# Opening of a fused attention and MLP kernel: second filler per attention, diagonals and clearing moved, last unit's copies reordered

## The edit

TensorE: behind each attention of the first seven units there is a filler (256 columns), one more at unit 1, and at units 7 and 8 a filler of 512 and 256 columns takes the place behind the scores where no attention follows. ScalarE: the decay diagonals of the first half and the clearing of the padded values are done before the first diagonal is copied, the second half's diagonals at unit 0 rather than unit 1; at the last unit (8) padded values and the part of x are made before its state and its high copies, which were first. For unit 8 VectorE's picks no longer wait for ScalarE's high copies; the copies wait for the picks, as in the units before it.

```diff
--- before.py
+++ after.py
@@ -660,7 +660,7 @@
 
 
                 dve.wait_ge(score_done, v + 1)
-                if v < FIRST - 1:
+                if v < FIRST:
                     dve.wait_ge(fill_done, v + 1)
                     reached(dve, state_done, v)
                 else:
@@ -1011,7 +1011,8 @@
             def first_tile():
 
                 slot_before, slot_behind = {3: 1, 7: 2}, {1: 0}
-                act.wait_ge(s_masks, 2)
+                decay_diagonals(0)
+                clear(result[:, 1:3, 0:2 * KT * HALF], zero_padded)
                 for v in range(FIRST):
                     c, x = divmod(v, PER_CHUNK)
                     if x == 0:
@@ -1022,12 +1023,10 @@
                     if v > 0:
                         copy_states(v - 1, level_banks(0, v), v + 1)
                         copy_high(v - 1, 0)
-                    if v == FIRST - 1:
-                        copy_high(v, 0)
                     if x == 0 and c < CHUNKS_PER_TILE:
                         fill_diagonal(v + 1)
-                    if v < 2:
-                        decay_diagonals(v)
+                    if v == 0:
+                        decay_diagonals(1)
                     if x == 0 and 0 < c < CHUNKS_PER_TILE:
                         x_hi_part(c - 1, 0, c - 1, token_bank(0, c - 1))
                     if v in slot_behind:
@@ -1035,11 +1034,11 @@
                     if v == 1:
                         act.wait_ge(s_slope, 16)
                         nc.scalar.activation(neg_slope[:], neg_slope[:], ACT.Copy, scale=-1.0).then_inc(s_negated, 1)
-                        clear(result[:, 1:3, 0:2 * KT * HALF], zero_padded)
                     if c == CHUNKS_PER_TILE:
-                        copy_states(v, hid_pair, v + 1)
                         pad_last()
                         x_hi_part(c - 1, 0, c - 1, token_bank(0, c - 1))
+                        copy_states(v, hid_pair, v + 1)
+                        copy_high(v, 0)
                         fill_diagonal(v + 1)
 
             def tile1(t):
@@ -1257,7 +1256,7 @@
                 pe.wait_ge(rstate_done, 2 * (v + 1))
                 reached(pe, xlo_done, c - 1 if rep == 0 else c)
                 pe.wait_ge(mask_done, 2 * (v + 1))
-                if rep == 0:
+                if v < FIRST:
                     pe.wait_ge(high_picked, picked_through(v))
                 for e in range(2):
                     rows = slice(0, P if e else HALF if c == 0 else ROWS)
@@ -1331,6 +1330,11 @@
                         diagonal(v // PER_CHUNK + 1)
                     if 0 < v <= LAST * PER_CHUNK:
                         attend(v - 1, 0)
+                        warm(token_bank(0, v // PER_CHUNK)[:, 2 * P:4 * P] if v % PER_CHUNK else acc[2], PAIRS // 2)
+                    if v == 1:
+                        warm(token_bank(0, 0)[:, 2 * P:4 * P], PAIRS // 2)
+                    if v > LAST * PER_CHUNK:
+                        warm(acc[0 if v % PER_CHUNK else 2], PAIRS if v % PER_CHUNK else PAIRS // 2)
                 pe.wait_ge(mask_done, 2 * (FIRST - 1))
                 pe.wait_ge(high_picked, picked_through(FIRST - 2))
                 next_state(FIRST - 1, hid_pair)
```

## What the kernel has to compute

```python
for t in range(S):
    kt, vt, rt = (k[:, :, t], v[:, :, t], r[:, :, t])
    cur = np.einsum('bhd,bhe->bhde', u[None] * kt, vt)
    y[:, :, t] = np.einsum('bhd,bhde->bhe', rt, state + cur)
    state = w[None, :, :, None] * state + np.einsum('bhd,bhe->bhde', kt, vt)
...
x = attn_out.transpose(0, 2, 1, 3).reshape(B * S, H * D)
h = x @ w_in
x = (np.maximum(h, 0.0) + alpha * np.minimum(h, 0.0)) @ w_out
h = x @ w2_in
sp = np.where(h > 20.0, h, np.log1p(np.exp(np.minimum(h, 20.0))))
out = (h * np.tanh(sp)) @ w2_out
```

## Where the time went without the edit

| | before |
|---|---|
| median of three runs | 978.95 us |
| the profiled execution, its own time | 967.44 us |
| its span | 965.7 us |
| mean granted TensorE clock | 0.981 |
| TensorE matmul busy | 945.2 us, 98% |
| VectorE busy | 651.1 us, 67% |
| ScalarE busy | 637.5 us, 66% |
| GpSimd busy | 365.5 us, 38% |

### Its profile

How to read it: one execution, slowest core, us unless ns; L and a number is a source line. 1 busy time by engine, 2 the same in 40 slices (tenths; PEclk the granted TensorE clock), 3 DMA queues, 4 the chain that set the end, 5 groups by cost and what they waited for, 6 DMA issues and landing times.

```text
span 965.7 us, 24541 instructions
## 1 busy us (share of the span) xinstructions
PE 945.2 (98%) x9626; PEld 776.9 (80%) x9626; DVE 651.1 (67%) x1305; ACT 637.5 (66%) x1341; POOL 365.5 (38%) x643
## 2 busy tenths in 40 slices
PE   8988998999999999999999999999999999999998
PEld 5767887888888887888888888888888888888886
DVE  6677776666676666667643438867777777677776
ACT  7566664565555555555546668878777787787775
POOL 8686776667766766676502420000000000000000
PEclk9579999999999999999999999999999999999999
DMA  6245432232222122221023330100001000000000
GB/s 169 80 113 164 144 92 59 92 95 61 93 78 60 59 91 77 76 92 48 25 90 112 98 131 1 33 34 22 12 34 34 1 33 0 29 4 1 33 1 33
DMA packets 25996, 60.39 MB, mean 63 GB/s; under 512 B 5376, under 2 KB 11424, under 8 KB 25888
## 3 DMA queue, kind: packets, MB, share of 16 engines
q1 hardware_dynamic: 24016, 49.74, 17.2%
q10 hardware_dynamic: 1872, 9.18, 2.4%
HBM read 47.20 MB, written 9.44 MB: 59 GB/s over the span
## 4 chain that ended last, share of the span: by engine, by line
PE 91%; DVE 4%; ACT 2%; issue 2%; DMA 0%; DVEq 0%; ACTq 0%
PE acc L1192 40%; PE hid L1176 29%; PE lev L1176 10%; PE lev L1246 6%; PE tok L1267 2%; DVE scores L680 2%; PE lev L1219 1%; ACT scores L994 1%; PE acc L1150 1%; DVE hid L775 1%; PE hid L1246 0%; PE lev L1216 0%; PE acc L1304 0%; ACT scores L979 0%; ACT arena L954 0%
## 5 line engine op out<-in xcount | busy, mean ns | idle before, releaser
L1176 PE MATMUL hid<-x_parts,w_hi 128*128 128x512 f32 x864 | 290.7, 391 | 0.0
L1192 PE MATMUL acc<-g_hi,w_hi 128*128 128x512 f32 x573 | 227.4, 397 | 0.0
L1192 PE MATMUL acc<-g_hi,w_lo 128*128 128x512 f32 x573 | 223.6, 390 | 2.4 <-issue 2.4
L1176 PEld LDWEIGHTS hid<-x_parts,w_hi 128*128 128x128 f32 x864 | 163.0, 189 | 34.2 <-issue 0.2
L680 DVE COPY_PREDICATED scores<-mask,lev 64x128 f32<-64x128 int8 x430 | 153.3, 356 | 48.7 <-ACT scores L994 27.6
L1176 PE MATMUL hid<-x_parts,w_lo 128*128 128x512 f32 x432 | 168.9, 391 | 0.0
L1192 PE MATMUL acc<-g_lo,w_hi 128*128 128x512 f32 x573 | 161.7, 391 | 0.0
L775 DVE SCALAR_TENSOR_TENSOR hid<-relu_neg,neg_slope,hid 128x512 f32<-128x512 f32 x96 | 72.5, 755 | 100.4 <-ACT hid L1052 99.2
L1051 ACT ACTIVATE relu_neg<-hid 128x512 f32<-128x512 f32 x96 | 57.1, 595 | 119.7 <-PE hid L1176 117.6
L1192 PEld LDWEIGHTS acc<-g_hi,w_hi 128*128 128x128 f32 x573 | 107.5, 188 | 25.3 <-issue 2.6
L1192 PEld LDWEIGHTS acc<-g_lo,w_hi 128*128 128x128 f32 x573 | 107.8, 188 | 22.9
(11 more groups left out here) (117 smaller groups left out, 1418.0 us busy)
## 6 DMA issues: line engine op xcount, KB each, us to landing
arena<-rk_t SPq DMA_DIRECT2D x24, 448.0 KB, 4.5
w_raw<-weights SPq DMA_DIRECT2D x26, 384.0 KB, 3.1
arena<-rkv SPq DMA_DIRECT2D x19, 384.0 KB, 3.7
arena<-far_t SPq DMA_DIRECT2D x24, 224.0 KB, 2.9
arena<-rkv SPq DMA_DIRECT2D x48, 96.0 KB, 2.6
x_dram<-result ACTq DMA_DIRECT2D x6, 768.0 KB, 3.9
arena<-x_dram SPq DMA_DIRECT2D x6, 768.0 KB, 4.4
out<-result ACTq DMA_DIRECT2D x5, 768.0 KB, 3.3
```

What stands on the lines that cost most here:

```text
L1176: last = nc.tensor.matmul(to[:, 0:TILE], w[:, j, kt * P:(kt + 1) * P], x[:, par, kt], start=x is x_hi and w is w_hi and kt == 0, stop=x is ...
L1192: last = nc.tensor.matmul(acc[d][:, 0:TILE], w[:, j, cols], g[:, j % RING], start=j == 0 and g is g_hi and w is w_hi, stop=j == STEPS - 1 ...
```

## A guess before measuring

TensorE was taken to bound the kernel (98% busy), but VectorE the opening at full clock. About 7 us from the units and 4 from the opening's end, off 978.95, gave 968 us, between 957 and 978 in 8 of 10 cases.

## On the chip

Faster: a run takes 1.1% less time than it did.

The kernel with the change takes 975.19 us, the median of 20 runs (956.69 to 981.6), against 975.6 us before (20 runs, 964.97 to 984.16). The ratio is 0.9886, with a 95% interval of 0.9843 to 0.9929: faster, by less than 2%. This ratio takes only executions within 1.5% of each kernel's fastest, which is 9 of the 20 of the changed kernel (up to 967.37 us, all at the high clock) but 16 of the 20 before (up to 979.04), so it flatters the change. The means of all 20 and 20 are 970.3 and 974.0 us, a ratio of 0.996, and the two spreads overlap so far that these 40 times alone do not prove a gain.

The account below looks back on a forecast made before the run.

Parts of the forecast that it names:

- 7 us for the units: Opening, units 1 to 5: at the full clock they come 5.3 us apart instead of 6.6 to 8.5, about 7 us gained.
- 4 for the end of the opening and the first up-projection: Last unit's copies leave the last attention's path; its products and the first up-projection run at full clock: about 4 us more.
- I expect the clock to stay full: Opening: with fillers in TensorE's idle time and the diagonals moved, TensorE keeps the higher of its two clock levels.
- The forecast mechanism: Opening: the second state no longer waits for the diagonals at 20.4 us, just where the clock fell; fillers cover TensorE's idling.
- The idle time of 1.28 us ahead of the attention of every even unit: Opening: remaining gaps, put at 1.3 us before each attention, could let the clock fall all the same.
- The other side: Opening: clock falls anyway; eight fillers at about 1 us on the path, less 3 us from the moves, make 984 us.
- mostly inside the wait for VectorE: Opening, behind attentions: fillers cost some 0.5 us each, mostly hidden while TensorE waits for VectorE, which sets 5.3 us a unit.
- The last unit: End of the opening: high copies (1.52 us) and a state copy (0.66 us) leave the path of the last attention.

## Review

### Why the prediction held on the average and not in the single run

**The outcome and its cause.** 968 us were forecast, with 957 to 978; 975.19 is the median and 0.9886 (0.9843 to 0.9929) the ratio, where 968 over 978.95 is 0.989. That these two ratios agree is luck, since the measured one takes the executions of the changed kernel at the full clock alone; over all 20 and 20 it is 0.996. The main cause of the gain is that TensorE keeps its full clock through all or nearly all of the opening in about half of the executions (14 of 28 with a mean clock of 0.991 to 1.000, at 956.69 to 967.37 us), which no recorded execution before did (none of 34 above 0.982). As far as the counts go, it takes two parts of the change together. With the fillers alone the kernel took 978.82 us (ratio 1.0035), with the moved diagonals and clearing alone 976.45 us (0.9992), none of those 18 executions at the full clock; with both and nothing else, four of eight were at the full clock at 957.1 to 962.77 us, ratio 0.9805 (0.975 to 0.9859). But the diagonals, the clearing and the last unit's copies moved, with no filler, reached it too, in one of six at 953.4 us (ratio 0.9859), so the fillers raise the share at most and are not a condition.

**Where the gain lies: right, with terms that make up for each other.** The forecast put it into the opening: 7 us for the units and 4 for the end of the opening and the first up-projection, 11 in all. Between the profiled execution before and one at the full clock the spans differ by 10.3 us (965.7 to 955.4). Of these, 7.5 lie in the opening (the first up-projection began at 62.25 us instead of 69.78). Until unit 1's scores 0.7 us are gained, from there to unit 5's 5.6, less than forecast; the next three units lose 1.4, since the kernel before ran them at the full clock already and without fillers; behind the last scores 2.6 us are gained, and with 0.9 in the up-projection that makes 3.5 of the forecast 4. The other 1.9 us lie further back, where the forecast had put nothing, and were not traced to a cause.

**The starting point: of another kind than the rows.** The rows came from an execution of 967.44 us at a clock of 0.981. Only 9 of the 34 recorded executions before are of this kind (0.979 to 0.982, median 967.9 us). The gain worked out from it was taken off 978.95 us, which lies with the other 25. Off its own execution the sum gives 956.4 us, and the one profiled at the full clock took 957.18. So the sum was good for the full clock, and the 968 us are a value that the changed kernel seldom takes: only 3 of the first 20 timed runs lie between 962 and 974 us.

**"I expect the clock to stay full": the step that failed.** It was taken as certain in the sum, and it is true of half of the executions. The other half are at 974.72 to 981.6 us, so that the median is that of before. In the profiled one the clock fell at 31.3 us and came back at 75.7, a low stretch of 44 us against 23 and 10 before; the up-projection began at 82.91 us, 13.1 us later than before. Of these, 3.5 us were there before any fall, since the scores of unit 1 started at 18.15 us instead of 14.70 (the array came to its full level late); the rest is the long low stretch with the fillers in it. The range held the median, which lies at the lower edge of the slow half.

**The forecast mechanism was too narrow.** The argument was that the clock fell at 20.6 us because the second state waited there, for the diagonals that ended at 20.4 us. With the diagonals and the clearing moved and nothing else, that wait was gone, TensorE was busy 5.7 of the 6 us from 14 to 20 us, and the clock fell at 19.8 us. The Trainium skill, "TensorE: Matmul & The Clock Gate", section "HAM oscillation — how this bites in real kernels", lays such falls to idle stretches of TensorE between bursts; this run does not agree, since there was no such stretch ahead of the fall. With another 512-column filler in each even unit all six executions had a mean clock of 0.991 or more, but they were no faster: their mean was 965.1 us, against 964.0 for the six of the whole change beside them. The idle time of 1.28 us ahead of the attention of every even unit, which the forecast feared, stood in the execution at the full clock as well, and the clock held there.

**The other side: rightly described, somewhat oversized.** The forecast said that with a low clock eight fillers of about 1 us sit on the path and the time ends at 984 us. The median of the executions at the lower clock is 977.3 us. A filler of 256 columns measured 1.22 us there, with units 8.65 us apart instead of 7.4, and there were nine of them, one twice as long; but before, too, 25 of the 34 recorded executions had a clock of 0.960 to 0.975 and took 974.2 to 985.16 us, and the forecast added its loss to a median that held such a loss already. Against the nine others before (0.979 to 0.982, median 967.9 us) they are 9 us slower.

**Fillers "mostly inside the wait for VectorE": wrong.** The forecast had VectorE set the pace at the full clock, 5.3 us a unit, with the fillers inside its wait. But before the change the scores of neighbouring units at the full clock were 4.88 us apart already (49.54 to 54.42), and with the filler they are 5.64 (43.96 to 49.60). The difference, 0.76 us, is about the whole filler (0.70). With both moves and no filler the scores of units 2 and 3 were 5.00 us apart at the full clock, with the fillers 5.78. VectorE's busy share of ten microseconds went down from 9.50 to between 8.6 and 8.8, so it no longer sets the pace. That 5.3 lies near 5.64 is chance. The only execution at the full clock with both moves and no fillers took 953.4 us, 3.3 us below the best with them; it is a single one, but it points the same way.

**The last unit: a term too large.** The reorder was forecast to take 2.2 us of copies off the path. The last attention did start earlier, 3.0 us after the end of the last scores (56.04 to 59.05) instead of 5.1 (75.54 to 80.61, with the copies in the old order and the fillers; 5.2 with the old order and no fillers, 63.41 to 68.59, all but the last microsecond at the full clock), but the state copy, now behind it, holds up the last filler, and 1.0 us goes back (1.92 against 0.93 us between attention and projection). So about 1.1 us of the 2.2 remain. Alone the reorder gave a ratio of 0.9941 (0.9893 to 0.9989), with a median of 977.03 us against 977.67 and a mean of 975.5 against 977.1.

**What stays open.** Why the fillers and the moved diagonals help together and not alone, and what sets off one kind of execution or the other in the same program, was not found. One candidate was not tested: the point at which the array comes to its full level, which differs between executions of the same program. In nine profiles it was before 6, at about 10 or at about 17 us. The one execution that kept the full clock through the opening (957.18 us) had it before 6 us; all four with 10 us fell low at 19.8 to 23.8 us, whether or not the diagonals were moved (23.8 us in both with fillers). An early start alone is not enough: without fillers such an execution fell at 35.6 us. It may not be needed either: with the late start and the further filler a mean clock of 0.995 was reached, in 968.03 us. Since the start of the executions without a profile is not known, the counts of four in eight against none in 18 may in part be the draw of the start and not the work of the parts.

### What to carry to other kernels

A change that works through TensorE's clock has to be judged on many executions with the clock of each beside its time: one profile shows one of several outcomes, and a median can sit still while half of the executions are 18 us faster than the other half (959.6 against 977.3). Rows read from one kind of execution must not be subtracted from the time of another. Test the parts together as well as singly: two that never reached the full clock alone (none in 18) did in four of eight together. A filler behind the attention costs its own length, at the full clock (0.76 us a unit here) and at the low one (1.24), and one that writes a bank which a copy still reads turns a moved copy into a wait.

### What the runs showed of the hardware that was not expected

- A granted clock of 1.00 in the records does not mean that the array runs at the full level from the start. These are the first 96 score products, in a window recorded at 1.00, in the profile of the whole change at the lower mean clock and then the 96 of the next unit:

```profile
11.01 2.79 PE L1245 MATMUL lev<-arena 48*64 48x32 f32 x96
...
18.15 1.60 PE L1245 MATMUL hid<-arena 48*64 48x32 f32 x96
```

In the profile before the same first 96 took 1.60 us, and in the execution of the changed kernel at the full clock they came two microseconds sooner, since the products ahead of them were at the full level already (0.66 us where the others took 1.11):

```profile
5.91 0.66 PE L1156 MATMUL acc<-ident,power_rev 128*128 128x128 f32 x4 [1.09 <-DVE power_rev L657]
...
8.57 1.60 PE L1245 MATMUL lev<-arena 48*64 48x32 f32 x96
```

The matmuls' own durations tell the level, and the start of the full level moved between less than 6 and about 17 us among executions. The Trainium skill, "TensorE: Matmul & The Clock Gate", section "What's actually happening", says that the gate's measuring runs freely and does not start with the kernel, so that the point of the rise varies. That it varies, the traces agree; the page gives half a microsecond to either side, and here it is 11 us.

- The clock can stay at the lower level for 54 us (23.8 to 78.4 us, fillers alone), with TensorE recorded as busy 9.7 to 10 of every 10 us from 30 to 70 us. Busy time as recorded did not bring it back there.
- The mean granted clock orders the times only roughly: at 0.991 to 1.000 the executions with the further filler took 957.19 to 972.42 us. The slow level at the start is not in it: in the two profiles of the changed kernel the scores of unit 1 started at 14.01 and 18.15 us, both in windows recorded at 1.00.
